# Taking the matmuls of two products in turn instead of twelve and twelve

### What is the reference?

```python
def _moe_ref(x, w_in, w_out):
    h = x @ w_in
    g = np.maximum(0.01 * h, h)
    return g @ w_out

def _moe2_ref(x, w_in, w_out):
    h = x @ w_in
    sp = np.where(h > 20.0, h, np.log1p(np.exp(np.minimum(h, 20.0))))
    g = h * np.tanh(sp)
    return g @ w_out

x = attention(q, k, v)          # 1152 x 512
out = _moe2_ref(_moe_ref(x, ...), ...)
```

### What was edited?

In the turns where s % 16 is over 4 and s is under 94, all the waits of up(s) and of down(s - 4) come first, and then the 24 matmuls alternate: one of up(s), one of down(s - 4). The other turns stay as they were. The matmuls, their operands and the order within each product are the same.

```diff
-            def up(u):
+            def up_waits(u):
                 ...
+            def up_product(u, kt, n):
+                layer, bk, ft = unit(u)
+                a, b = PARTS[n]
+                made = pe.matmul(up_bank(u), w_slot(a, ft, kt * P, kt * P + P), (x_hi, x_lo)[b][:, kt, tokens(bk)],
+                                 start=(kt == 0 and n == 0), stop=(kt == DT - 1 and n == 2))
+                if kt == DT - 1 and n == 2:
+                    made.then_inc(up_ready, 1)
...
+            def down_waits(u):
                 pe.wait_ge(g_lo_done, u + 1)
...
+            def down_product(u, dt, n):
+                layer, bk, ft = unit(u)
+                if n == 0 and ft == 0 and 0 < bk <= NB:
+                    pe.wait_ge(y_lo_done, DT * (bk - 1) + dt + 1)
+                if n == 0 and ft == 0 and bk > NB:
+                    pe.wait_ge(y_act, DT * (bk - 1 - NB) + dt + 1)
+                a, b = PARTS[n]
+                made = pe.matmul(down_bank(dt), w_slot(a, ft, DM + dt * P, DM + dt * P + P), (g_hi, g_lo)[b][:, u % NG, :],
+                                 start=(ft == 0 and n == 0), stop=(ft == NF - 1 and n == 2))
+                if n == 2 and dt == DT - 1:
+                    made.then_inc(down_done, 1)
+                elif n == 2 and ft == NF - 1:
+                    made.then_inc(y_ready, 1)
...
+            def up_and_down(s):
+                up_waits(s)
+                down_waits(s - LAG)
+                for dt in range(DT):
+                    for n in range(3):
+                        up_product(s, dt, n)
+                        down_product(s - LAG, dt, n)
 
             for s in range(LAG, UNITS + LAG):
-                if s < UNITS:
-                    up(s)
-                if s >= LAG:
+                if s < UNITS - 2 and s % NF > LAG:
+                    up_and_down(s)
+                else:
+                    if s < UNITS:
+                        up(s)
                     down(s - LAG)
```

More of the change, by code:

```diff
@@ L758, in up @@
                     pe.wait_ge(gate_done, u - NM - NU + 1)
+            def up_product(u, kt, n):
[5 more added lines that the diff above has]
+                    made.then_inc(up_ready, 1)
+            def up(u):
+                up_waits(u)
                 for kt in range(DT):
[L760 to L763, removed]
+                    for n in range(3):
+                        up_product(u, kt, n)
             for step in range(STEPS):
@@ L775, in _ @@
                     keep_warm()
-            def down(u):
-                layer, bk, ft = unit(u)
+            def down_waits(u):
                 pe.wait_ge(g_lo_done, u + 1)
@@ L783, in down @@
                     pe.wait_ge(x_added, GROUPS)
-                for dt in range(DT):
[L785 to L794, removed]
@@ L795, in down @@
-                last.then_inc(down_done, 1)
-            for s in range(LAG, UNITS + LAG):
-                if s < UNITS:
-                    up(s)
-                if s >= LAG:
+            def down_product(u, dt, n):
[11 more added lines that the diff above has]
+                    made.then_inc(y_ready, 1)
@@ new lines, in down @@
+            def down(u):
+                down_waits(u)
+                for dt in range(DT):
+                    for n in range(3):
+                        down_product(u, dt, n)
+            def up_and_down(s):
+                up_waits(s)
+                down_waits(s - LAG)
+                for dt in range(DT):
+                    for n in range(3):
+                        up_product(s, dt, n)
+                        down_product(s - LAG, dt, n)
+            for s in range(LAG, UNITS + LAG):
+                if s < UNITS - 2 and s % NF > LAG:
[3 more added lines that the diff above has]
+                        up(s)
```

### What did one profiled run look like?

One profiled execution on the slowest core, in us unless ns is written; L12 is line 12 of the kernel. 1 busy time (PEld: TensorE's weight loads), 2 busy tenths in 40 slices (PEclk: granted clock), 3 DMA queues, 4 the chain that ended last, 5 costly groups with the idle time before them and its releaser, 6 DMA issues.

```text
span 632.1 us, 13002 instructions
## 1 busy us (share of the span) xinstructions
PE 621.8 (98%) x5236; PEld 560.4 (89%) x5236; DVE 439.2 (69%) x878; ACT 314.5 (50%) x595; POOL 245.5 (39%) x202
## 2 busy tenths in 40 slices
PE   7999999999999999999999999999999999999997
PEld 7867767677767789999999999999999999999997
DVE  4788888888888466734433343349999988888886
ACT  3677776777778634212111033345555645445552
POOL 3876877878779479600000026755100000000000
PEclk9999999999999999999999999999999999999999
DMA  6834426334321024400000003321000100001001
GB/s 201 252 105 146 107 84 188 78 114 135 90 81 68 34 101 181 153 2 2 1 0 1 1 29 111 128 114 53 2 1 1 51 1 1 2 1 51 0 2 50
DMA packets 16365, 42.97 MB, mean 68 GB/s; under 512 B 1841, under 2 KB 3377, under 8 KB 16305
## 3 DMA queue, kind: packets, MB, share of 16 engines
q1 hardware_dynamic: 16304, 42.15, 20.7%
HBM read 31.52 MB, written 2.36 MB: 54 GB/s over the span
## 4 chain that ended last, share of the span: by engine, by line
PE 91%; DVE 5%; DMA 1%; issue 1%; POOL 1%; ACT 1%; SPq 0%; DVEq 0%; POOLq 0%; ACTq 0%
PE ps L761 30%; PE ps L790 28%; PE ps L738 13%; PE ps L704 11%; PE ps L720 8%; DVE numer L608 1%; DMA q_first<-in_q_dram 1%; PE ps L668 1%; DVE numer L606 1%; DVE expo L624 1%; DVE denom L621 1%; DVE g_lo L614 1%; DVE numer L627 0%; DVE g_raw L630 0%; DVE x_lo L636 0%
## 5 line engine op out<-in xcount | busy, mean ns | idle before, releaser
L761 PE MATMUL ps<-x_hi,w_st 128*128 128x384 f32 x768 | 213.3, 339 | 0.0
L790 PE MATMUL ps<-g_hi,w_st 128*128 128x384 f32 x768 | 210.6, 335 | 1.8 <-DVE x_lo L636 1.2
L348 POOL TENSOR_TENSOR w_st<-w_raw,w_st 128x512 fp32r<-128x512 f32 x64 | 89.6, 1426 | 141.5 <-ACT w_st L428 141.5
L790 PEld LDWEIGHTS ps<-g_hi,w_st 128*128 128x128 f32 x768 | 140.0, 188 | 2.7 <-issue 1.5
L761 PEld LDWEIGHTS ps<-x_hi,w_st 128*128 128x128 f32 x768 | 140.5, 188 | 0.9 <-issue 0.7
L761 PE MATMUL ps<-x_lo,w_st 128*128 128x384 f32 x384 | 129.9, 338 | 0.0
L790 PE MATMUL ps<-g_lo,w_st 128*128 128x384 f32 x384 | 128.6, 335 | 0.0
L342 POOL TENSOR_SCALAR prob<-prob,recip 128x1152 f32<-128x1152 f32 x72 | 88.6, 1231 | 43.5 <-DVE recip L557 42.6
L539 DVE TENSOR_SCALAR_CACHE_REDUCE prob<-ps 128x1152 f32<-128x1152 f32 x72 | 97.7, 1357 | 8.8 <-PE ps L704 8.3
L587 DVE TENSOR_TENSOR g_raw<-ps,g_raw 128x384 f32<-128x384 f32 x48 | 26.6, 554 | 102.6 <-ACT g_raw L452 102.6
L398 ACT ACTIVATE prob<-prob,negmax 128x1152 f32<-128x1152 f32 x72 | 91.4, 1270 | 5.1 <-DVE prob L539 5.1
(11 more groups left out here) (52 smaller groups left out, 578.6 us busy)
## 6 DMA issues: line engine op xcount, KB each, us to landing
w_raw<-in_w_dram SPq DMA_DIRECT2D x32, 512.0 KB, 3.5
q_st<-q_raw SPq DMA_DIRECT2D x28, 288.0 KB, 5.0
k_raw<-in_k_dram SPq DMA_DIRECT2D x16, 288.0 KB, 3.2
v_all<-in_v_dram SPq DMA_DIRECT2D x16, 288.0 KB, 4.0
q_raw<-in_q_dram SPq DMA_DIRECT2D x7, 576.0 KB, 3.6
out_dram<-y_out SPq DMA_DIRECT2D x12, 192.0 KB, 2.0
q_raw<-in_q_dram SPq DMA_DIRECT2D x2, 288.0 KB, 4.6
q_first<-in_q_dram SPq DMA_DIRECT2D x2, 288.0 KB, 6.3
```

The source lines that it names most:

```text
L348: pool.tensor_tensor(w_slot(1, u % NF, c.start, c.stop), w_raw[:, u % NR, c], w_slot(0, u % NF, c.start, c.stop).bitcast(F32), ALU.subtrac ...
L761: last = pe.matmul(up_bank(u), w_slot(a, ft, kt * P, kt * P + P), (x_hi, x_lo)[b][:, kt, tokens(bk)], start=(kt == 0 and n == 0), stop=(kt ...
L790: last = pe.matmul(down_bank(dt), w_slot(a, ft, DM + dt * P, DM + dt * P + P), (g_hi, g_lo)[b][:, u % NG, :], start=(ft == 0 and n == 0), ...
```

### How long did it take before?

| what | value |
|---|---|
| median of 3 runs | 635.29 us (635.18 to 635.49) |
| profiled execution | 633.87 us, span 632.1 us |
| TensorE busy | 621.8 us, 98% of the span |
| VectorE busy | 439.2 us, 69% |
| ScalarE busy | 314.5 us, 50% |
| GpSimd busy | 245.5 us, 39% |
| matmuls at L761 (up) and L790 (down) | 1152 each |
| granted TensorE clock | 0.999 |
| chain that ended last | TensorE 91%, VectorE 5% |

### What did the forecast say?

The prediction took TensorE as the bound where the change acts, at 174.3 ns a matmul step. With no new waits, 19 more bank changes x 64 turns x 3.5 ns took 4.3 us off, giving 631.0 us, range 625.5 to 636.0.

### What happened to the run time?

New time over old: 1.0066, so slower.

The changed kernel takes 638.55 us (median of 6 runs, 637.85 to 639.61), the kernel before 635.23 us (median of 6, 633.83 to 635.49). The ratio is 1.0066, with a 95% interval of 1.0053 to 1.0078: slower by 0.66%, or 3.3 us by the medians. The profiled execution has a span of 636.7 us, against 632.1 us.

The account below looks back on a forecast made before the run.

Parts of the forecast that it names:

- That TensorE is the bound: In stretches of layers one and two: TensorE busy for all of 90.00 and 70.00 us, 174.3 ns from start to start.
- the time could then only move by the step between matmuls or by new waits: Where the change acts: matmuls, columns and weight loads stay, so only the matmul step or a newly opened wait moves time.
- That a change of PSUM bank saves about 3.5 ns, 4.3 us in all: In 64 interleaved turns: 19 more bank changes a turn, each counted at about 3.5 ns, take 4.3 us off.
- That some 2 us of slack are left and no wait opens: In a layer two turn: interleaved, g_lo comes at about 563.3 and down starts at 565.3, so no wait should open.
- The way to the other side that was named: VectorE falls behind after block starts, down waits some tenths in part of layer two's 31 turns: about 638 us; slower 0.13.

### Why was the prediction wrong?

It forecast 631.0 us, faster, in a range of 625.5 to 636.0, and gave slower a chance of 0.13; measured were 638.55 us, against 635.23 before.

The main cause of the outcome: alternating makes an up product end 1.9 us later in its turn and asks for the down's g_lo 2.1 us earlier, and at two places there was not that much to give. One is the join, where the last turns of layer one meet the first of layer two. There GpSimd is still splitting weights, and VectorE operations that take 0.36 and 0.56 us by themselves take up to 1.4 and 1.7 us beside it. That had used up the slack in the old order already, and the new order adds 1.8 us of such delay at the last g_lo of layer one and the operation behind it. TensorE's waits there rose from 1.2 to 4.5 us. The other place is the end, where they rose from 0.5 to 1.3 us. Together they are 4.1 of the 4.2 us that the feed-forward layers grew between the two profiled executions. Alternating in just 17 of the 64 turns, beside these places, gave the whole loss: 639.45 us against 634.21. With all 64 turns alternated but GpSimd's splits in the first turns of layer two cut to 8 of 512 columns, the waits at the join were gone and the kernel took 633.86 us against 634.21.

Point by point:

- **That TensorE is the bound** in the steady stretches was right. That the time could then only move by the step between matmuls or by new waits was right too.
- **That a change of PSUM bank saves about 3.5 ns, 4.3 us in all: wrong, and the failed term of the sum.** It was read from up taking 2.12 us and down 2.08 us for 12 matmuls, and taken at about half of what that would give if the bank were the cause. With a bank change at every matmul the turn of 24 stayed at 4.20 us, and the mean step from start to start at 175.0 ns (175.00 before, 174.98 after). With 39 turns alternated, none of them beside the join or the end, the feed-forward layers took 418.4 us, as before. No saving shows, so the difference of 0.04 us has another cause, which no run looked for. Half of the low end of its 6 to 13 ns would also have been 3 ns and not 3.5, which changes nothing here.
- **That some 2 us of slack are left and no wait opens: right where it was read, wrong as a statement on the kernel, and the step that turned the forecast the wrong way.** In the steady stretch the slack came out at 2.2 us. At the join there had been none before the change: the down of turn 55, the eighth turn of layer two, had to start 0.25 us late, at 449.51, right after its g_lo came at 449.46. The step that failed was to take one turn of a quiet stretch for all 64, with the join's wait of 1.2 us in plain sight in the trace.
- **The way to the other side that was named** (VectorE falls behind after block starts, the bank is worth nothing, about 638 us) came within 0.6 us of the measured time and had the engine and the bank right. The closeness is in part luck: it had some tenths of a microsecond in many turns, where it was 0.8 to 1.4 us at four places. The ordinary block starts opened no wait, the join of the layers and the end opened all. And it named VectorE's lack of idle time, not GpSimd beside it.
- **One turn carries over a quarter of the loss in the traces.** The last up of layer one feeds VectorE just ahead of layer two's first, which comes 12 matmuls behind it instead of 24. With that turn alone put back to twelve and twelve, the first of the longer waits at the join fell from 2.60 to 1.39 us, and the feed-forward layers took 421.4 us instead of 422.6. The timed difference, 638.17 us for 638.55, is too small to tell from noise.
- **A wait that is avoided can come back.** With the turns at the join and the end put back and alternation taken up again at turn 56, the ninth of layer two, that turn waited 1.71 us and the kernel took 635.50 us against 634.21: VectorE, with half a microsecond of idle time in a turn, had not caught up. Left out until the block after that, the feed-forward layers took no longer than before.
- **At the end** the turns go back to twelve and twelve, so the last three ups come 2.1 and 4.2 us apart while VectorE needs 3.7 us for each. It starts the last stretch behind, and TensorE waits 1.3 us for it instead of 0.5. With the join's waits gone through the cut in GpSimd's work, these 1.3 us stayed; no run put the last turns alone back.

### What carries over to other kernels?

When a reordering makes results later and their use earlier, look for the turn with the least slack, not the typical one: go through every place where the engine now waits, and every place where a producer arrives just as it is wanted, at joins, block starts and ends. A bound engine gains nothing from a new order of the same instructions unless its step from start to start changes, and a difference of 1 to 2% between two kinds of instruction is no evidence for one cause among several. If work is to be interleaved, leave it in its old order beside joins until the other engines have caught up. Here that took the waits away and gained nothing (635.62 us against 635.03 with 39 turns alternated), as there was nothing to gain. Moving what slows the other engines there might do it too; the run that shows this leaves out work and is no kernel to use.

### What did the runs show of the hardware?

- Of a VectorE and a GpSimd operation that start within some 10 ns of each other one is held up, and a few nanoseconds decide which. Before the change the g_lo subtraction at 415.89, recorded 1 ns after GpSimd's first operation, took 0.56 us, and GpSimd's took 1.72. After it the one at 418.20, recorded 7 ns after GpSimd's at 418.19, took 1.70 us, and GpSimd's took 1.29. In the two kernels all 11 such pairs of turns 37 to 47 went the first way before the change and the second way after it. The Trainium skill says in SBUF — State Buffer, section "SBUF: two separate sides", that the two share a port pair under an exclusive lock, held for the whole instruction by whichever starts first, and that a VectorE operation with two SBUF inputs asks for it. The traces agree in what they show: one of the two was held up and not both (which one came first the records cannot tell at 1 ns), the delay of 1.14 us stayed under one GpSimd operation, and the numerator with two SBUF inputs took 1.53 us beside GpSimd's full splits and 0.56 in the run in which GpSimd's two short ones took 0.36 us. One SBUF input did not always spare an operation: the first numerator operation, which has one, took up to 1.44 us for 0.36, while the layer-one maximum of a PSUM and an SBUF input took 0.54 us at 415.51 in the midst of GpSimd's work (in the run with turn 47 put back).
- Changing the PSUM bank at every matmul showed neither a cost nor a saving: 24 matmuls of 384 fp32r columns took 4.20 us, 175 ns each at the full granted clock (2.4 GHz), with 24 bank changes in a turn as with 5.
